# The last w_out piece computed one expert at a time, with two engines copying and SyncE waiting

## The edit

In the last group the last piece of w_out is left out of `ffn_out` and done in `end()`: 18 matmuls of 224 columns for the first expert (`sums(0, d)`), then 18 for the second, with the transposes of the first expert's rows placed between them. ScalarE and VectorE take turns in copying the sums, and each copies one half of every row (384 of 768 columns), from a PSUM bank of its own (banks 0 and 7). A scatter waits for both halves of its rows. SyncE, not GpSimd, waits for all stores.

```diff
--- before.py
+++ after.py
@@ -239,6 +239,7 @@
         H_BANK, Y_BANK, IN_BANK, OUT_BANK = 0, EC // 2, 0, 1
         SEL_BANK = [EC // 2, 0]
         RT = psum[:, 7]
+        END_BANK = (IN_BANK, 7)
         rt_thr = RT[:, 112:112 + E]
         rt_sum = RT[0:P, 120:120 + 4 * G]
         rt_idx = RT[0:P, 184:184 + 3 * TILES]
@@ -321,6 +322,12 @@
         rows_turned = sem("rows_turned")
         rows_taken = sem("rows_taken")
         out_stored = sem("out_stored")
+        end_summed = sem("end_summed")
+        end_taken_act = sem("end_taken_act")
+        end_taken_dve = sem("end_taken_dve")
+        end_turned = sem("end_turned")
+        end_rows_act = sem("end_rows_act")
+        end_rows_dve = sem("end_rows_dve")
 
 
         XT0, TURNED0, GATE0, X_TURNED0, TOK0 = 1, 5, 3, 3, 2
@@ -507,6 +514,7 @@
                         sp.wait_ge(w_split, splits(u + 1))
                         sp.dma_start(ffn_parts[ffn_piece(u)], unit[:, u % UNIT_RING, :, 0:D].bitcast(F32)
                                      ).then_inc(late_stored[ffn_piece(u) - PRE_ALL], 16)
+            sp.wait_ge(out_stored, 16 * TILES * E)
 
 
         @block.gpsimd
@@ -584,6 +592,15 @@
                         pool.indirect_dma_start(out=out, out_offset=at(tok_idx[:, (2 * q + i) % IDX_RING, t:t + 1]),
                                                 in_=o_rows[:, TILES * i + t, :], in_offset=None).then_inc(out_stored, 16)
 
+            def scatter_end():
+                for i in range(2):
+                    for t in range(TILES):
+                        wait(end_rows_act, TILES * i + t + 1)
+                        wait(end_rows_dve, TILES * i + t + 1)
+                        pool.indirect_dma_start(out=out, out_offset=at(tok_idx[:, (E - 2 + i) % IDX_RING, t:t + 1]),
+                                                in_=o_rows[:, TILES * i + t, :], in_offset=None).then_inc(out_stored, 16)
 
             def store_suit(r):
                 wait(suit_done, r + 1)
@@ -624,8 +641,9 @@
                     gather_w2(2 * q + 2, range(early, EC))
                     gather_w1(2 * q + 3)
                     gather_w2(2 * q + 3)
-                scatter(q)
-            wait(out_stored, 16 * TILES * E)
+                if q < GROUPS - 1:
+                    scatter(q)
+            scatter_end()
 
 
         @block.tensor
@@ -945,10 +963,53 @@
                     w_high, w_low = part(unit, u, d)
                     for i, (w, g) in enumerate(((w_high, g_high), (w_high, g_low), (w_low, g_high))):
                         last = pe.matmul(psum[:, OUT_BANK + d, 0:PAIR], w, g[:, m % 2, :],
-                                         start=(m == 0 and i == 0), stop=(m == FC - 1 and i == 2))
+                                         start=(m == 0 and i == 0),
+                                         stop=(m == (FC - 1 if q < GROUPS - 1 else FC - 2) and i == 2))
                     if m == FC - 1 and d < DC - 1:
                         last.then_inc(out_done, 1)
                 last.then_inc(unit_used, 1)
+            def end():
+                q, m = GROUPS - 1, FC - 1
+                u = out_unit(q, m)
+                pe.wait_ge(g_split, FC * q + m + 1)
+                wait_parts(u)
+                def sums(half, d):
+                    own = slice(CAP * half, CAP * half + CAP)
+                    if half == 1:
+                        pe.wait_ge((end_taken_act, end_taken_dve)[d % 2], d // 2 + 1)
+                    w_high, w_low = part(unit, u, d)
+                    for i, (w, g) in enumerate(((w_high, g_high), (w_high, g_low), (w_low, g_high))):
+                        last = pe.matmul(psum[:, OUT_BANK + d, own], w, g[:, m % 2, own],
+                                         start=False, stop=True, skip_group_check=True)
+                    last.then_inc(end_summed, 1)
+                def turn(half, t):
+                    n = TILES * half + t
+                    pe.wait_ge(end_taken_act, DC // 2 * (half + 1))
+                    pe.wait_ge(end_taken_dve, DC // 2 * (half + 1))
+                    for side in range(2):
+                        pe.wait_ge((end_rows_act, end_rows_dve)[side], n)
+                        for i in range(DC // 2):
+                            last = pe.transpose(psum[0:P, END_BANK[side], 128 * i:128 * i + 128],
+                                                out_dT[:, DC // 2 * side + i, CAP * half + t * P:CAP * half + t * P + P], ident[:])
+                        last.then_inc(end_turned, 1)
+                for d in range(DC):
+                    sums(0, d)
+                sums(1, 0)
+                turn(0, 0)
+                for d in range(1, DC // 2):
+                    sums(1, d)
+                turn(0, 1)
+                for d in range(DC // 2, DC):
+                    sums(1, d)
+                for t in range(TILES):
+                    turn(1, t)
 
             keep_busy(BUSY_SEARCH)
             spread_thr(0)
@@ -968,9 +1029,9 @@
                     ffn_in(q, m)
                     if m > 0:
                         ffn_out(q, m - 1)
-                ffn_out(q, FC - 1)
-            for piece in range(ROWS):
-                turn_rows(GROUPS - 1, piece)
+                if q < GROUPS - 1:
+                    ffn_out(q, FC - 1)
+            end()
 
 
         @block.scalar
@@ -1156,9 +1217,27 @@
                 for m in range(FC):
                     if s == in_unit(q, m) + (2 if m > 0 else 1):
                         round_g(q, m)
-            take_out(GROUPS - 1)
-            for piece in range(ROWS):
-                take_rows(GROUPS - 1, piece)
+            def take_end(half, d):
+                act.wait_ge(end_summed, DC * half + d + 1)
+                own = slice(CAP * half, CAP * half + CAP)
+                act.copy(out_dT[:, d, own], psum[:, OUT_BANK + d, own]).then_inc(end_taken_act, 1)
+            def take_end_rows(half, t):
+                n = TILES * half + t
+                act.wait_ge(end_turned, 2 * n + 1)
+                act.copy(o_rows[:, n, 0:D // 2], psum[0:P, END_BANK[0], 0:D // 2]).then_inc(end_rows_act, 1)
+            for d in range(0, DC, 2):
+                take_end(0, d)
+            act.wait_ge(out_stored, 16 * 2 * TILES * (GROUPS - 1))
+            take_end(1, 0)
+            take_end_rows(0, 0)
+            take_end(1, 2)
+            take_end_rows(0, 1)
+            take_end(1, 4)
+            for t in range(TILES):
+                take_end_rows(1, t)
 
 
         @block.vector
@@ -1570,6 +1649,27 @@
                 fill(r)
             go(LAST)
 
+            def take_end(half, d):
+                dve.wait_ge(end_summed, DC * half + d + 1)
+                own = slice(CAP * half, CAP * half + CAP)
+                dve.tensor_copy(out_dT[:, d, own], psum[:, OUT_BANK + d, own]).then_inc(end_taken_dve, 1)
+            def take_end_rows(half, t):
+                n = TILES * half + t
+                dve.wait_ge(end_turned, 2 * n + 2)
+                dve.tensor_copy(o_rows[:, n, D // 2:D], psum[0:P, END_BANK[1], 0:D // 2]).then_inc(end_rows_dve, 1)
+            for d in range(1, DC, 2):
+                take_end(0, d)
+            dve.wait_ge(out_stored, 16 * 2 * TILES * (GROUPS - 1))
+            take_end_rows(0, 0)
+            take_end(1, 1)
+            take_end_rows(0, 1)
+            take_end(1, 3)
+            take_end(1, 5)
+            for t in range(TILES):
+                take_end_rows(1, t)
 
 # ---- launch: one core; inputs and outputs as the reference has them ----
 _INS = ['q', 'k', 'v', 'moe_w_gate', 'moe_w1', 'moe_w2', 'moe2_w_in', 'moe2_w_out', 'moe2_alpha']
```

## The program it belongs to

```python
scores = scale * np.matmul(q, k.transpose(0, 1, 3, 2)) - np.log(S)
attn = 1.0 / (1.0 + np.exp(-scores)); x = attn @ v   # B,H,S,D = 4,12,448,64
...
flat = (x @ w_gate).flatten(); order = np.argsort(-flat)
for idx in order:                                    # greedy, cap = 224 each
    tok, e = (int(idx) // E, int(idx) % E)
    if assigned[tok] >= 0 or counts[e] >= cap:
        continue
    assigned[tok] = e
    counts[e] += 1
...
h = np.maximum(x[mask] @ w1[e], 0.0); out[mask] = h @ w2[e]   # 768, 1024, 768
...
h = x @ w_in                                         # 768 to 2048
g = np.maximum(h, 0.0) + alpha * np.minimum(h, 0.0)
return g @ w_out                                     # 2048 to 768
```

## Baseline

| what | value |
|---|---|
| median of 3 runs | 1049.4 us (1048.82 to 1050.76) |
| profiled execution: its own time, its span | 1050.24 us, 1048.6 us |
| PE busy | 996.9 us (95%) |
| DVE, ACT, POOL busy | 568.6, 392.6, 189.4 us |
| PE's share of the chain that ended last | 84% |
| granted TensorE clock, mean | 0.989 |

### Profiler output for the unedited kernel

How to read it: one execution, slowest core, us unless ns; L and a number is a source line. 1 busy time by engine, 2 the same in 40 slices (tenths; PEclk the granted TensorE clock), 3 DMA queues, 4 the chain that set the end, 5 groups by cost and what they waited for, 6 DMA issues and landing times.

```text
span 1048.6 us, 16652 instructions
## 1 busy us (share of the span) xinstructions
PE 996.9 (95%) x6515; PEld 854.9 (82%) x6515; DVE 568.6 (54%) x1289; ACT 392.6 (37%) x629; POOL 189.4 (18%) x202
## 2 busy tenths in 40 slices
PE   7999999988969999999999999999999999999994
PEld 5555555558968898799989999998999999999993
DVE  4344444698646828947862774695458546211110
ACT  5677667301331123346222225641121455222213
POOL 0011001114520011234201025440101336000001
PEclk9999999999989999999999999999999999999998
DMA  9999995416588576766878846578785446966501
GB/s 209 273 267 276 264 282 189 166 40 228 176 249 292 193 225 191 262 173 197 308 267 225 258 160 153 178 253 337 231 237 189 145 133 189 395 222 212 180 1 53
DMA packets 121475, 222.32 MB, mean 212 GB/s; under 512 B 51424, under 2 KB 69216, under 8 KB 121408
## 3 DMA queue, kind: packets, MB, share of 16 engines
q1 hardware_dynamic: 87152, 120.11, 36.7%
q0 software_dynamic: 21280, 91.59, 28.0%
q10 hardware_dynamic: 12976, 9.70, 3.9%
HBM read 184.84 MB, written 36.52 MB: 211 GB/s over the span
## 4 chain that ended last, share of the span: by engine, by line
PE 84%; DVE 9%; issue 2%; ACT 2%; DMA 1%; POOL 0%; DVEq 0%; POOLq 0%; ACTq 0%
PE psum L947 19%; PE psum L935 19%; PE psum L912 11%; PE psum L882 11%; PE psum L674 8%; PE psum L658 6%; DVE hits L1460 4%; PE psum L877 2%; PE psum L642 2%; PE psum L685 1%; PE psum L907 1%; DMA stage<-x_rows,tok_idx 1%; PE psum L829 1%; DVE unit L1360 1%; PE psum L693 1%
## 5 line engine op out<-in xcount | busy, mean ns | idle before, releaser
L947 PE MATMUL psum<-g_high,unit 128*128 128x448 f32 x768 | 231.1, 369 | 4.5 <-DVE g_low L1388 4.3
L935 PE MATMUL psum<-y_high,unit 128*128 128x448 f32 x768 | 230.8, 368 | 4.4 <-ACT below L1089 4.3
L947 PEld LDWEIGHTS psum<-g_high,unit 128*128 128x128 f32 x768 | 144.3, 188 | 19.1 <-DVE g_low L1388 7.9
L935 PEld LDWEIGHTS psum<-y_high,unit 128*128 128x128 f32 x768 | 144.3, 188 | 17.8 <-ACT below L1089 5.8
L947 PE MATMUL psum<-g_low,unit 128*128 128x448 f32 x384 | 140.3, 365 | 0.0
L935 PE MATMUL psum<-y_low,unit 128*128 128x448 f32 x384 | 140.3, 365 | 0.0
L1360 DVE TENSOR_TENSOR unit<-raw,unit 128x768 fp32r<-128x768 f32 (+1 forms) x106 | 110.1, 1061 | 53.3 <-ACT unit L1062 45.2
L912 PE MATMUL psum<-h_high,unit 128*128 128x224 f32 x672 | 118.1, 279 | 10.9 <-issue 10.9
L1088 ACT ACTIVATE above<-psum 128x448 f32<-128x448 f32 x64 | 35.0, 547 | 248.2 <-PE psum L935 248.2
L1383 DVE SCALAR_TENSOR_TENSOR below<-below,neg_alpha,above 128x448 f32<-128x448 f32 x64 | 43.8, 684 | 146.7 <-ACT below L1089 146.6
L882 PE MATMUL psum<-x_high,unit 128*128 128x224 f32 x672 | 117.3, 276 | 0.0
(11 more groups left out here) (173 smaller groups left out, 1303.3 us busy)
## 6 DMA issues: line engine op xcount, KB each, us to landing
unit<-ffn_parts SPq DMA_DIRECT2D x120, 768.0 KB, 6.4
ffn_parts<-pre_parts POOLq DMA_DIRECT2D x24, 768.0 KB, 6.8
ffn_parts<-unit SPq DMA_DIRECT2D x8, 768.0 KB, 6.1
q_in<-in_q_dram SPq DMA_DIRECT2D x24, 224.0 KB, 5.3
v_in<-in_v_dram SPq DMA_DIRECT2D x24, 224.0 KB, 7.2
x_rows<-x_tok POOLq DMA_DIRECT2D x8, 672.0 KB, 6.0
rank_in<-suit_flat POOLq DMA_DIRECT2D x6, 896.0 KB
k_in<-in_k_dram SPq DMA_DIRECT2D x23, 224.0 KB, 7.1
```

What stands on the lines that cost most here:

```text
L935: last = pe.matmul(psum[:, IN_BANK, 0:PAIR], w, y[:, c, :], start=(c == 0 and i == 0), stop=(c == DC - 1 and i == 2))
L947: last = pe.matmul(psum[:, OUT_BANK + d, 0:PAIR], w, g[:, m % 2, :], start=(m == 0 and i == 0), stop=(m == FC - 1 and i == 2))
```

## Expected

TensorE was taken to bound the end until 1030.48 us, then a serial tail of copies, transposes, scatters and transfers. Gains of 0.7 (last scatter), 1.3 (pile) and 0.4 (wait) sum to 2.4, giving 1047.0 us, range 1045.3 to 1048.8.

## On the chip

Change in run time: -0.43%.

The changed kernel takes 1044.98 us (median of 8 runs, 1041.98 to 1046.55), the kernel before, run beside it, 1049.0 us (8 runs, 1047.32 to 1050.96). The ratio is 0.9957, with a 95% interval from 0.9947 to 0.9967: 4.5 us less by the ratio, 4.0 by the medians.

What follows compares the result with a forecast made beforehand.

Steps and rivals of the forecast that it cites:

- The direction: Whole kernel: faster by over 0.2% at chance 0.56, within 0.2% at 0.40, slower at 0.04.
- Twice as many matmuls of half the width: Last piece: 36 matmuls of 224 columns take 4.0 us against 3.65 for 18 of 448, 0.35 us more TensorE.
- the second expert's sums: Last piece on TensorE: half two's sums end near 1032.8 us, its first rows ready near 1034.7, its last near 1035.8.
- The first scatter: GpSimd in the tail: starts near 1031.7 us, 1.7 us earlier, with first rows ready near 1031.0 instead of 1032.6.
- The last was forecast 0.7 earlier: GpSimd's last scatter in the tail: starts near 1036.4 us against 1037.10, a gain of 0.7 us.
- The piled-up transfers: Four final transfers: the last needed some 3 us after its issue; with the first two gone early, 1.3 us less.
- the price of the last wait: Kernel end: SyncE's wait for the stores in place of GpSimd's saves another 0.4 us.
- exit and completion "in no row": Stretch after the transfers, from about 1041.2 to 1048.6 us: taken as exit and completion that no profile row shows.
- The waking: Kernel end: GpSimd wakes late from its wait, the reason given for the 0.4 us from SyncE's wait.
- the strongest way to the other side: Tail: handoffs and transposes stalling half two's sums start the last scatter 2.5 us later: 1051.8 us; chance of slower 0.04.
- the extra handoffs: Tail: two semaphores a copy, a single bank a side and GpSimd's double waits cost 0.2 to 0.3 us each.

## Review

### Why the prediction was wrong

The main cause of the gain is the last wait. Each engine ends its program with a DRAIN instruction; GpSimd's takes 6.8 us, and the span ends 0.2 us after it. In the kernel before GpSimd first waited for all stores, so these 6.8 us began 0.4 us after the last byte, and 7.4 us went by from that byte to the end. With the wait on SyncE they count from the end of GpSimd's last scatter and run beside the transfers. The kernel before with this one line changed took 1045.12 us against 1048.76, and the full change without it 1046.68.

Point by point, in us since the start of the last matmul of w_in, the common point of the traces (the last byte to within 0.2; differences are taken before rounding). "Change, GpSimd waits" is the full change with the last wait put back on GpSimd, "before, SyncE waits" the kernel before with nothing but that wait moved:

| | before | all of the change | change, GpSimd waits | before, SyncE waits |
|---|---|---|---|---|
| first scatter starts | 10.6 | 8.8 | 8.8 | 10.6 |
| last scatter starts | 14.3 | 13.7 | 13.7 | 14.3 |
| last scatter has run | 15.2 | 14.6 | 14.6 | 15.2 |
| last byte arrives | 18.3 | 17.2 | 17.2 | 18.2 |
| GpSimd's drain starts | 18.8 | 13.4 | 17.6 | 12.6 |
| GpSimd's drain ends | 25.5 | 21.4 | 24.4 | 22.0 |
| span ends | 25.8 | 21.6 | 24.6 | 22.2 |

- The direction and the steps up to the last scatter were right. Twice as many matmuls of half the width cost little: the second expert's sums were forecast to end 10.0 us behind the common point and end at 9.7. The first expert's transposes fit between the second's matmuls.
- The first scatter was forecast 1.7 us earlier and starts 1.7 us earlier. The last was forecast 0.7 earlier and starts 0.6 earlier. It comes late against the first because the second expert's rows come only after its last sum; GpSimd stood idle for 1.44 us between its second scatter and its third.
- The piled-up transfers were put at 1.3 us. The last byte came only 1.1 us earlier in all, of which 0.5 is left for the pile. This term was too large, and with SyncE waiting the arrival of the last byte doesn't set the end at all: it comes some 4 us before GpSimd's drain is over.
- The step that failed is the price of the last wait. The prediction took what follows the last byte as exit and completion "in no row", the same in both kernels, and gave SyncE's wait 0.4 us because GpSimd would wake late. The stretch has a row, GpSimd's drain. Moving the wait was worth 3.6 us at the old end (25.8 to 22.2) and 3.0 us at the new one (24.6 to 21.6). The waking was no part of it: GpSimd's drain starts 0.4 us after the last byte, and in the changed kernel SyncE is past its own wait 0.4 us after the last byte too. No run shows a late waking.
- As measured, the sum is 0.6 for the last scatter and 3.6 for the wait, 4.2 us instead of 2.4, and the time, 1044.98 us, fell just below the range, which ended at 1045.3. Two sums in the prediction are also off by about 0.1 us: 36 matmuls at 0.34 us for three are 4.1 us and not 4.0, and a last scatter 2.5 us later than before, the strongest way to the other side, gives 1051.9 us and not 1051.8. That way did not come about: the extra handoffs did not hold the last scatter back.

The runs leave little room for another cause than the time at which GpSimd may begin its drain. It isn't the waker's name: with ScalarE waiting the tail is the same 4.4 us. It isn't the empty instruction that the kernel puts behind GpSimd's waits: without it the tail was 7.6 us. And it isn't the waiting for the very last store: with GpSimd waiting for three of the four last scatters, its drain started 1.2 us ahead of the last byte, took the same 6.77 us, and the span ended 5.8 us after that byte. In all eight kernels the drain ends 6.8 to 6.9 us after the later of two events, its own start and the end of GpSimd's last scatter, and the span ends 0.2 us after the drain. Whether the stores had landed when it began, or landed in the middle of it, made 0.1 us at most.

What GpSimd does in these 6.8 us stays open. The drains of the other engines took 0.01 to 0.7 us.

The two gains overlap. SyncE's wait alone takes 3.6 us off the old end, the order by experts with the shared copies alone 1.1, and all together 4.2, not 4.7. These 1.1 are 0.6 for the earlier last scatter and 0.5 for the shorter pile, and the second part is worth nothing once the drain runs beside the transfers: in the four kernels in which SyncE or ScalarE waits, the span ended 7.9 to 8.0 us after the start of the last scatter, whether the last byte came 3.5 or 4.0 us after it.

### What to carry to other kernels

Let an engine that has nothing left to issue wait for the last stores, and let GpSimd, when it issues them, run out of its program at once: here that one line was worth 3.0 to 3.6 us. From then on the end goes by when GpSimd's last scatter has run, and no longer by when its bytes arrive. A stretch behind the last row of a timeline isn't a constant; read the rows of the engines' queues there, and ask which engine is held until when, before it is left out of the sum. When two traces of a noisy kernel are compared, count from a common instruction close to the change.

### What the runs showed of the hardware

- GpSimd's DRAIN at the end of its program took 6.77 us in all four kernels in which its last scatter was long done. Where its queue reached the drain ahead of the last scatter, it ended 6.8 to 6.9 us after that scatter had run, whenever the bytes arrived. The drains of the other engines took 0.01 to 0.7 us.
- From the last byte to the end of the span: 7.4, 7.4 and 7.6 us with GpSimd waiting for all stores. With SyncE or ScalarE waiting, 4.0 to 4.4 us.
- GpSimd issues row scatters of 112 rows 1.24 us apart whenever rows are ready, and starts the first 0.8 us after its rows are copied (1026.71 to 1027.51 in the changed kernel).
- Runs of one and the same kernel differ by up to 5 us (before: 1046.02 to 1051.22 in 25 runs), more than the whole gain. In two traces part of it was a stage of 40 us in which TensorE was busy for 29.74 or 33.06 us, at a granted clock of 0.87 or 0.91.
